# One block for all stages, and six tiles instead of four ahead of one output: attention and two MLPs on one core

### Which function is being tuned?

```python
f = 1.0 / (1.0 + np.exp(-f_logit))
for t in range(S):
    state = f[:, :, t, :, None] * state + np.einsum('bhd,bhe->bhde', k[:, :, t], v[:, :, t])
    y[:, :, t] = np.einsum('bhd,bhde->bhe', q[:, :, t], state)
...
u = x + (xt @ U @ V).transpose(0, 2, 1)                 # xt = x.transpose(0, 2, 1)
x = u + np.maximum(u @ w_ch1, 0.0) @ w_ch2              # 384 -> 1536 -> 384
...
h = gelu_tanh(x @ w_in)                                 # 384 -> 1024
u, v = (h[..., :d_ff // 2], h[..., d_ff // 2:])
v_n = (v - mu) / np.sqrt(var + 1e-06) * g_ln
gated = u * (np.einsum('ts,bsd->btd', w_sg, v_n) + b_sg[None, :, None])
out = x + gated @ w_out
```

### What was edited?

All three parts now return functions for each engine instead of opening a block, and one block calls them one behind the other. The meeting of all engines between the parts is replaced by waits: the gated MLP's loads wait for the last hidden tile of the first part, GpSimd for the last sum, and the tiles of the first batch element on TensorE for the additions that free their PSUM banks. The flag is read by each engine behind the gated MLP without a block's end ahead of it; SyncE waits for the stores before it branches. Separately, phase 0 of the first body has six tiles ahead of the chunk's output and one behind it, where it had four and three. The order of the loads of the gated MLP's weights is otherwise kept, with the wait for the x2 stores moved ahead of `w_out`.

```diff
+FIRST_BEFORE = 6
...
-        def share(c):
+        def share(b, c):
             first = sum(BEFORE[:c]) + sum(BEHIND[:c])
-            middle = first + BEFORE[c]
-            return bundles[first:middle], bundles[middle:middle + BEHIND[c]]
+            middle = first + (FIRST_BEFORE if (b, c) == (0, 0) else BEFORE[c])
+            return bundles[first:middle], bundles[middle:first + BEFORE[c] + BEHIND[c]]
...
-        block = ctx.enter_context(nc.Block())
-
-        @block.sync
-        def _(sp):
+        def sync(sp):
...
+        done = {
+            "last_hid": (filled, (B - 1) * GROUPS + G_HID + (TH - 1) * (KT + CT) + KT),
+            "x2": (x2_done, B * TH * CT),
+            "x2_added": x2_added,
+            "flag": (max_done, 3),
+        }
...
+            sp.wait_ge(*attended["last_hid"])
             for i in range(TT):
                 sp.dma_start(w_sgT_raw[:, i, :], w_sgT_v[:, i, :]).then_inc(sg_loaded[i], 16)
+            sp.wait_ge(later["stage_free"], B * TH * 16)
             for i in range(W_OUT):
...
-            for par in range(2):
-                sp.wait_ge(stored[par], B * OUT // 2 * 16)
...
+            pool.wait_ge(*attended["x2"])
...
                         if i == 0:
                             pe.wait_ge(x2_lo, b + 1)
+                        if first and i == 2:
+                            pe.wait_ge(*attended["flag"])
+                        if first and i == TT - 1:
+                            pe.wait_ge(attended["x2_added"], B * TH * CT - 2)
...
                     elif kind == "u":
+                        if first and i < 2:
+                            pe.wait_ge(attended["x2_added"], B * TH * CT - 1 + i)
...
+        def all_stored(engine):
+            for stored in mlp_done["stored"]:
+                engine.wait_ge(stored, mlp_done["stores"])
+
         def if_flagged(engine):
-            return engine.If(engine.value_load(common["flag"][0:1, 0:1]) > 0)
+            engine.wait_ge(*mlp_done["flag"])
+            flag = engine.value_load(common["flag"][0:1, 0:1], min_val=0, max_val=1)
+            if engine is nc.sync:
+                all_stored(engine)
+            return engine.If(flag > 0)
...
+        block = ctx.enter_context(nc.Block())
+
+        @block.tensor
+        def _(pe):
+            attention["tensor"](pe)
+            mlp["tensor"](pe)
+            again["tensor"](pe)
```

More of the change, by code:

```diff
@@ L49, in matmul_split, with attention_and_first_mlp @@
     return nc.tensor.matmul(out, ll, rh, start=False, stop=stop)
-def attention_and_first_mlp(nc, common, early, later, fkq_in, v_in, U4_in, V4_in, w1, w2, x2_dram):
+def attention_and_first_mlp(nc, outer, common, early, later, fkq_in, v_in, U4_in, V4_in, w1, w2, x2_dram):
     G_MIX, G_UT, G_HID = 0, 1, 1 + TH * CT
@@ L65, in sem @@
         def sem(name):
-            return ctx.enter_context(nc.semaphore(name))
+            return outer.enter_context(nc.semaphore(name))
         w1_h = sb("w1_h", [P, CT, F1], F32R)
@@ L268, in _, with gpsimd @@
             later["load_x2"](sp)
-        @block.gpsimd
-        def _(pool):
+        def gpsimd(pool):
             def constants():
@@ L311, in _, with scalar @@
             later["lo_of_x2"](pool)
-        @block.scalar
-        def _(act):
+        def scalar(act):
             def exp(n):
@@ L441, in phase @@
                 attending = a < B
-                before, behind = share(c)
+                before, behind = share(b, c)
                 if c == 0 or attending:
@@ L493, in _, with vector @@
             store_x2(B - 1, 1)
-        @block.vector
-        def _(dve):
+        def vector(dve):
             def constants():
@@ L693, in _, with tensor @@
                     phase(a, a - 1, c)
-        @block.tensor
-        def _(pe):
+        def tensor(pe):
             def turn_x(n):
@@ L901, in _, with buffers_of_both @@
                         turn_max()
-def buffers_of_both(nc, ctx):
+        done = {
[4 more added lines that the diff above has]
+        }
+        return {"sync": sync, "gpsimd": gpsimd, "scalar": scalar, "vector": vector, "tensor": tensor}, done
+def buffers_of_both(nc, outer, ctx):
     with ExitStack() as first:
@@ L935, in buffers_of_both @@
     later["stage"] = sb("stage", [P, CT, NT])
-    later["stage_free"] = ctx.enter_context(nc.semaphore("stage_free"))
+    later["stage_free"] = outer.enter_context(nc.semaphore("stage_free"))
     return early, later
@@ L1006, in prefetch, with gated_mlp @@
                  lo_of_weights=lo_of_weights, early_pieces=len(columns))
-def gated_mlp(nc, common, later, sems, w_in, g_ln, w_sgT_in, b_sg, w_out, x2_dram, outT):
+def gated_mlp(nc, outer, common, attended, later, sems, w_in, g_ln, w_sgT_in, b_sg, w_out, x2_dram, outT):
     TT = NC
@@ L1096, in _ @@
             sp.dma_start(bias[:, :], b_sg.partition_broadcast(P)).then_inc(small_in, 16)
-            sp.wait_ge(later["stage_free"], B * TH * 16)
             load_x2(1, 1)
@@ L1350, in _, with everything_again @@
             batch(B - 1, 1)
-def everything_again(nc, common, q, k, v, f_logit, x_dram, U, V, w1, w2, w_in, g_ln, w_sgT, b_sg, w_out, outT, guard):
+        ends = {"stored": stored, "stores": B * OUT // 2 * 16, "flag": attended["flag"]}
+        return {"sync": sync, "gpsimd": gpsimd, "scalar": scalar, "vector": vector, "tensor": tensor}, ends
+def everything_again(nc, outer, common, q, k, v, f_logit, x_dram, U, V, w1, w2, w_in, g_ln, w_sgT, b_sg, w_out, outT, guard, all_stored):
     ident = common["ident"]
@@ L1370, in sem @@
         def sem(name):
-            return ctx.enter_context(nc.semaphore("g_" + name))
+            return outer.enter_context(nc.semaphore("g_" + name))
         rows = sb("rows", [P, NC, 4, P])
@@ L1485, in _, with gpsimd @@
                 store_out(B - 1)
-        @block.gpsimd
-        def _(pool):
+        def gpsimd(pool):
             with guard(pool):
+                all_stored(pool)
                 nc.gpsimd.memset(minus_half[:, :], -0.5).then_inc(pool_set_up, 1)
@@ L1497, in _, with scalar @@
                     nc.gpsimd.tensor_tensor(rstd[:, :], var_eps[:, :], minus_half[:, :], ALU.pow).then_inc(rstd_done, 1)
-        @block.scalar
-        def _(act):
+        def scalar(act):
             with guard(act):
+                all_stored(act)
                 with act.Fori(0, PAIRS) as n:
@@ L1628, in _ @@
             with guard(dve):
+                all_stored(dve)
                 attention()
@@ L1712, in _ @@
             with guard(pe):
+                all_stored(pe)
                 attention()
@@ L1716, in _ @@
                     second_mlp(b)
+        return {"sync": sync, "gpsimd": gpsimd, "scalar": scalar, "vector": vector, "tensor": tensor}
 def program(nc, q, k, v, f_logit, fkq, v_rows, moe_U4, moe_V4, moe_w_ch1, moe_w_ch2,
@@ L1732, in program @@
         with ExitStack() as parts:
-            early, later = buffers_of_both(nc, parts)
-            sems = {name: parts.enter_context(nc.semaphore("w2_" + name))
+            early, later = buffers_of_both(nc, ctx, parts)
+            sems = {name: ctx.enter_context(nc.semaphore("w2_" + name))
                     for name in ("w_hi", "w_lo", "x2_in", "x2_hi", "x2_lo")}
-            sems["w_loaded"] = [parts.enter_context(nc.semaphore(f"w2_loaded{i}")) for i in range(2)]
+            sems["w_loaded"] = [ctx.enter_context(nc.semaphore(f"w2_loaded{i}")) for i in range(2)]
@@ L1737, in program @@
             prefetch(nc, sems, later, moe2_w_in, x2_dram)
[L1738 to L1742, removed]
+            attention, attention_done = attention_and_first_mlp(nc, ctx, common, early, later, fkq, v_rows,
+                                                                moe_U4, moe_V4, moe_w_ch1, moe_w_ch2, x2_dram)
@@ new lines, in program @@
+            mlp, mlp_done = gated_mlp(nc, ctx, common, attention_done, later, sems, moe2_w_in, moe2_g_ln, moe2_w_sgT,
+                                      moe2_b_sg, moe2_w_out, x2_dram, outT)
+        again = everything_again(nc, ctx, common, q, k, v, f_logit, x_dram, moe_U4, moe_V4, moe_w_ch1, moe_w_ch2,
+                                 moe2_w_in, moe2_g_ln, moe2_w_sgT, moe2_b_sg, moe2_w_out, outT, if_flagged, all_stored)
+        block = ctx.enter_context(nc.Block())
+        @block.sync
@@ new lines, in _ @@
+        def _(sp):
+            attention["sync"](sp)
+            mlp["sync"](sp)
+            again["sync"](sp)
+        @block.gpsimd
+        def _(pool):
+            attention["gpsimd"](pool)
+            mlp["gpsimd"](pool)
+            again["gpsimd"](pool)
+        @block.scalar
+        def _(act):
+            attention["scalar"](act)
+            mlp["scalar"](act)
+            again["scalar"](act)
+        @block.vector
+        def _(dve):
+            attention["vector"](dve)
+            mlp["vector"](dve)
+            again["vector"](dve)
```

### What did one profiled run look like?

One profiled execution on the slowest core, in us unless ns is written; L12 is line 12 of the kernel. 1 busy time (PEld: TensorE's weight loads), 2 busy tenths in 40 slices (PEclk: granted clock), 3 DMA queues, 4 the chain that ended last, 5 costly groups with the idle time before them and its releaser, 6 DMA issues. The chain is left out here.

```text
span 705.1 us, 13107 instructions
## 1 busy us (share of the span) xinstructions
PE 692.4 (98%) x5507; PEld 662.8 (94%) x5507; DVE 408.2 (58%) x731; ACT 238.0 (34%) x436; POOL 82.6 (12%) x95
## 2 busy tenths in 40 slices
PE   8999999999999999999999999899999999999997
PEld 7988999999999999999999999799989999998996
DVE  7979946647556557656525232286563555656244
ACT  6556524315423315323204122173033205213210
POOL 1112000000000000000000212134032003203000
PEclk9999999999999999999999999999999999999999
DMA  8992122212113212110002300530030030000001
GB/s 250 292 278 60 59 66 68 75 55 90 55 56 91 65 42 90 56 40 35 1 1 79 112 34 1 185 118 1 34 101 1 1 125 11 1 34 34 0 1 68
DMA packets 28427, 48.83 MB, mean 69 GB/s; under 512 B 3040, under 2 KB 14528, under 8 KB 28368
## 3 DMA queue, kind: packets, MB, share of 16 engines
q1 hardware_dynamic: 25168, 43.27, 20.0%
q10 hardware_dynamic: 3200, 4.72, 1.9%
HBM read 38.54 MB, written 9.44 MB: 68 GB/s over the span
## 5 line engine op out<-in xcount | busy, mean ns | idle before, releaser
L47 PE MATMUL ps_m<-hid_h,w_h 128*128 128x384 f32 x288 | 98.4, 342 | 0.0
L47 PE MATMUL ps_m<-uT_h,w_h 128*128 128x384 f32 x288 | 97.9, 340 | 0.0
L49 PE MATMUL ps_m<-hid_h,w_l 128*128 128x384 f32 x288 | 96.4, 335 | 0.0
L49 PE MATMUL ps_m<-uT_h,w_l 128*128 128x384 f32 x288 | 96.4, 335 | 0.0
L48 PE MATMUL ps_m<-uT_l,w_h 128*128 128x384 f32 x288 | 96.3, 334 | 0.0
L48 PE MATMUL ps_m<-hid_l,w_h 128*128 128x384 f32 x288 | 96.2, 334 | 0.0
L518 DVE SCALAR_TENSOR_TENSOR hid_l<-ps_m,hid_h 128x384 fp32r<-128x384 f32 x96 | 52.7, 554 | 58.0 <-ACT hid_h L41 58.0
L41 ACT ACTIVATE hid_h<-ps_m 128x384 fp32r<-128x384 f32 x96 | 46.7, 491 | 100.5 <-PE ps_m L49 100.4
L47 PE MATMUL psum<-w_sgT_h,vn_h 128*128 128x384 f32 x192 | 64.1, 334 | 0.0
L48 PE MATMUL psum<-w_sgT_l,vn_h 128*128 128x384 f32 x192 | 64.1, 334 | 0.0
L49 PE MATMUL psum<-w_sgT_h,vn_l 128*128 128x384 f32 x192 | 64.1, 334 | 0.0
(11 more groups left out here) (155 smaller groups left out, 1431.3 us busy)
## 6 DMA issues: line engine op xcount, KB each, us to landing
fkq<-fkq_dram SPq DMA_DIRECT2D x71, 224.0 KB, 3.0
v<-v_rows_dram SPq DMA_DIRECT2D x24, 256.0 KB, 3.9
w_raw<-moe_w_ch_dram SPq DMA_DIRECT2D x8, 576.0 KB, 6.6
x_dram<-stage ACTq DMA_DIRECT2D x8, 576.0 KB, 3.0
out_dram<-o_sb SPq DMA_DIRECT2D x24, 192.0 KB, 1.9
x_a<-x_dram SPq DMA_DIRECT2D x2, 1152.0 KB, 6.5
w_sgT_raw<-moe_w_sgT_dram SPq DMA_DIRECT2D x6, 384.0 KB, 6.2
x_b<-x_dram SPq DMA_DIRECT2D x2, 1152.0 KB, 7.5
```

The source lines that it names most:

```text
L47: nc.tensor.matmul(out, lh, rh, start=start, stop=False)
L49: return nc.tensor.matmul(out, ll, rh, start=False, stop=stop)
```

### What were the times without the change?

| what | value |
|---|---|
| profiled execution, its own time | 706.82 us |
| its span in the profile | 705.1 us |
| PE busy | 692.4 us (98%) |
| DVE, ACT, POOL busy | 408.2, 238.0, 82.6 us |
| last matmul of the first block starts | 446.70 us |
| last addition of that block on VectorE starts, and takes | 447.67 us, 0.56 us |
| last matmul of the second block starts | 699.69 us |
| last store issued | 701.31 us |
| stores of the output, median from issue to landing | 1.9 us |
| DVE busy in 60:70 and in 70:80 us | 9.93 us, 9.98 us |
| ACT busy in 60:70 and in 70:80 us | 5.89 us, 8.87 us |

### What was expected?

TensorE, busy for 98% of the span, was taken to set the end, so its idle or slow-clock time counts. The sum was 706.1 - 2.2 - 1.7 - 0.7 + 1.3 = 702.8 us, range 701.2 to 704.8 us.

### Did it help?

The edit hardly moved the run time (-0.34%).

The changed kernel took 704.01 us, the median of 15 runs (702.96 to 705.35); the kernel before took 706.8 us over its 15 runs (705.08 to 707.99). The ratio is 0.9966 with a 95% interval from 0.9958 to 0.9975, that is 1.8 to 3.0 us less. A second series on another occasion gave 0.9961 (0.9950 to 0.9973).

What follows compares the result with a forecast made beforehand.

Steps and rivals of the forecast that it cites:

- The whole idle time of 2.2 us at the border goes away: Border of first part and gated MLP: TensorE's 2.23 us idle is wholly removed, as the first tile's data are ready.
- The clock's fall behind the gap, 1.7 us, goes away: Behind the border gap: mean granted clock of 0.66 over 5 us loses 1.7 us of TensorE work; expected gone.
- 0.7 us at the end: Between last store's issue and span's end, 3.8 us: one engine meeting and the late flag load fall away, saving 0.7 us.
- The six tiles cost 1.3 us: First body, phase 0: two more tiles fill waits of 0.41 and 1.17 us but delay output and query; net +1.3 us.
- The slower end, at about 708 us: Wait at 71 us passes 2 us, clock loses another 1.7 us, border keeps most of its gap; chance of slower 0.02.

### Why was the prediction right?

The main cause of the gain is the border between the first part and the gated MLP. The profiled execution with a single block has 0.17 us from the start of the last matmul of the one to the start of the first of the other, where the kernel before had 2.56 us. The single block without the six tiles took 702.52 us against 706.15 us, a ratio of 0.9939 (0.9920 to 0.9958); the whole change reached only 0.9966. The forecast was 702.8 us from 706.1 us, 3.3 us less; 2.8 us less were measured by the medians, 2.4 us by the ratio. In per cent the gain is 0.34 (0.25 to 0.42), so the more than 0.3% that the forecast thought likely is what was measured, but not by a clear margin.

The forecast had four terms, and a story for a slower end.

- *The whole idle time of 2.2 us at the border goes away.* Right, and measured as 2.39 us. The data of the first tile was there, and the waits for the last additions, which end at 450.3 us, concern later tiles.
- *The clock's fall behind the gap, 1.7 us, goes away.* Right in mechanism: with useless products in the gap and the same start of the gated MLP, the granted clock was 1.00 over the five microseconds where it was 0.66, and the stretch to the end of the work took 249.8 us instead of 251.5 us. The size was wrong for the median. The fall comes in about half of the executions of the kernel before, so those products saved only 0.8 us (ratio 0.9988, 0.9977 to 0.9999). A price read from one profile was taken as that of every execution. It was also taken off the wrong start: 706.1 us, the median of three runs, lies by its time among the executions that kept their clock (705.08 to 706.41 us of the 15), and those had no fall to win back; the profiled execution with the fall took 706.82 us. Without that term the forecast's own sum is 706.1 - 2.2 - 0.7 + 1.3 = 704.5 us; 704.01 us were measured.
- *0.7 us at the end.* About right: the stretch from the last store's issue to the end was 0.8 us shorter in the profiled execution. What stands behind the store's landing went from 1.9 to 0.8 us, and to 2.3 us with the path for flagged decays in a block of its own again. The landing itself took from 1.9 to 3.4 us after the issue in the profiles of kernels with a single block, so a single execution can lose all of this again.
- *The six tiles cost 1.3 us, put ahead of the first body's first output instead of four, since ScalarE and VectorE work in the tiles' order and bring the output's copy and the query late.* Right: 1.38 us in the traces, with the copy at 71.9 us (71.2 less the later start of that execution, forecast 71.3) and new waits of 0.98 and 0.53 us. Left out was that these two waits can pull the clock down as well, which costs a further 1.56 us. In the kernel before, the six tiles alone made it 2.8 us slower (ratio 1.0039, 1.0025 to 1.0053); with useless products in the two waits 1.0 us (1.0014, 1.0004 to 1.0024), and the clock stayed up there. In the changed kernel, 4 of 10 executions of the second series lie 1.5 us or more above the other six, with a mean granted clock of 0.995 to 0.997 where those have 0.998 or more. The first series has no such clean split: 3 of its 15 executions have 0.997.
- *The slower end, at about 708 us.* One half of it happened in single executions: the clock fell at 74 us, after waits much shorter than the 2 us that this story asked for. The other half, a gap kept at the border for code or data, did not.

So the clock's share was put too high by about 0.9 us (1.7 less 0.8), and the six tiles' cost too low by up to 0.6 us (4 of 10 times 1.56). The 702.8 us came out 1.2 us low, inside the range of 701.2 to 704.8 us: the start was 0.7 us under the 706.8 us that 15 runs of the kernel before gave, and the clock's share added to it. The single block's four profiles all begin the second batch element 0.3 to 1.3 us later than the four with the old blocks, where VectorE waited longer for the first load of v; why it landed later stays open, and the medians leave little room for a cost of it.

### What carries over to other kernels?

Where the engine that sets the time stands still at a block's border, let the stages follow each other on each engine and wait only for what the next tile reads or overwrites: this was worth 2.4 us here, before any effect of the clock. Before tiles are moved ahead of a step to fill a wait, list what the other engines do for those tiles in program order: here 2.9 us of evacuations and weight pieces came to stand ahead of the copy that the next phase needed, and filling 1.6 us of waits made 2.3 us of new ones, and 1.4 us were lost from start to start. With that one constant back at four this kernel was 1.1 to 1.5 us faster by medians of different series. If a gap can't be closed, a few products of no use in it can still keep the clock: worth 0.8 us here (ratio 0.9988, 0.9977 to 0.9999). And before a fall of the clock is priced from one profile, look in how many executions it comes, by their single times and mean clocks.

### What did the runs show of the hardware?

The granted clock falls from 2.4 to 1.2 GHz behind gaps of TensorE that are short. Behind 2.23 us of idle time it fell in about half of the executions, by their times and mean clocks; where a profile has it, it is 1.7 us of lost work. Behind waits of 0.98 and 0.53 us, with the three short transposes between them, it fell in two of the four profiles that have them unfilled (0.57 over the four microseconds that follow), and cost 1.56 and 1.55 us. With the waits cut to 0.31 and 0 us in one kernel, and the gap to 0.86 us in another, their profiles show 1.00 there. The same code with the same waits, to within 0.01 us, came out either way.

The Trainium skill, in TensorE: Matmul & The Clock Gate (The HAM clock gate), says that the gate goes by how busy the array has been recently, and that what it looks at does not start anew with the kernel. By that rule the same wait may or may not bring a fall, and these traces agree: 1.00 in one profile of the changed kernel and 0.57 in another, over the same four microseconds.

The landing of one and the same store varies as well: the stores of the output take 1.9 us from issue to landing in the median of 24, but SyncE saw the last one 2.2 us after its issue in one execution of the changed kernel and 3.4 us after it in another.
